# One product per weight block for both batches, and layer two's weights converted later, in an attention and two-expert-layer kernel

### What is the reference?

```python
# x (2, 11456, 128); inducing (32, 128); w1 (8, 128, 1024), w2 (8, 1024, 128) in each of two MoE layers
h   = mab(I, x)            # per batch: 32 inducing points attend to all points
att = mab(x, h)            # every point attends to the 32 rows of its batch's h

# MoE 1 on att (22912 rows)
xn = x / (norm(x) + 1e-6); en = expert_emb / (norm(expert_emb) + 1e-6)
logits = xn @ en.T / tau
out[row] = gate * (relu(x[row] @ w1[e]) @ w2[e])      # e = argmax(logits), gate = softmax(logits)[e]

# MoE 2 on the output of MoE 1
logits = x @ w_gate + modality_bias[modality_id]
out[row] = gate * (relu(x[row] @ w1[e]) @ w2[e])      # e = argmax(logits)
```

### What does the change do?

- G: one product per half of an expert's w1 gives the rows of both batches at once (16 products of 128x512 in place of 32). Its output rows are h of batch 0 twice, then h of batch 1 twice; after the split these are high and low of batch 0, high and low of batch 1 in G's first half. DMAs between parts of SBUF, in four groups, copy batch 1's 64 rows to both partition halves of G's second half (`move`) and batch 0's onto the partitions that batch 1's had (`repeat`). The rows of G now go high, low, high, low over E4T's high, high, low, low only after these copies; `g_spread` counts them, and TensorE waits for it before layer one.
- The scores of chunks 0, 1 and 2 and the first router of chunks 0 and 1 are issued among G's products and splits (`PE_EARLY`, `ACT_EARLY`, `DVE_EARLY`), and only steps -2 and -1 of the filling are left.
- The first four blocks of layer one's w1 are loaded near the end of the first stage, the other four during G. W1B is no longer loaded and split in the first stage, but loaded from the ScalarE queue after it; two experts are split behind G and three in each of steps -2 and -1, by ScalarE and VectorE (`up_weights`). W2B is loaded from the ScalarE queue too and split by GpSimd (`convert_down`, as W2A) between its tasks of steps -3 to -1. TensorE waits for both behind step -1.
- In steps -2 and -1 the small tasks are spread over the eight units of layer one (`spread`).

```diff
...
@@ -233,7 +237,16 @@
-        W1B_FROM = 3
+        NG = 2 * NE
+        GROUP = 4
+        def w1b_raw(e):
+            return w2raw[:, e + 2, :] if e + 2 < NE else spare[:, e + 2 - NE, :]
+        def w2b_raw(e):
+            return W2Braw[:, e + 1, :] if e + 1 < NE else spare[:, 2, :]
...
@@ -270,6 +283,10 @@
+        def spread(tasks, first):
+            return {first + k: [task for u in (2 * k, 2 * k + 1) for task in tasks.get(u, ())] for k in range(NF)}
         def e_slot(eng, p):
...
@@ -298,6 +315,16 @@
         modw = modality_id.bitcast(i32).rearrange("(n w) -> n w", w=2)
+        W1B_EARLY = 2
+        ACT_EARLY = {4: (4,), 9: (8,), 11: (11,)}
+        DVE_EARLY = {2: (2, 3, 4), 8: (5, 6), 9: (7,), 10: (8, 9), 12: (10,), 13: (11, 12)}
+        PE_EARLY = {4: (1,), 7: (5,), 11: (8,)}
+        def up_weights(c):
+            n = (NE - W1B_EARLY) // 2
+            return [(NF + 2 + 2 * k, W1B_EARLY + (c + 2) * n + k) for k in range(n)]
         def high_low(eng, kind, dst, e, a):
...
@@ -323,10 +350,10 @@
-            def load_w1b(e):
+            def load_w1a(e):
                 if e >= 4:
-                    sp.wait_ge(s["w_lo_ready"], e - 3)
-                sp.dma_start(wraw[:, e % 4, :], w1b[e, :, :]).then_inc(s[f"w1b_loaded{e % 4}"], 16)
+                    sp.wait_ge(s["g_product"], 2 * (e - 3))
+                sp.dma_start(wraw[:, e % 4, :], w1a[e, :, :]).then_inc(s[f"w1a_loaded{e % 4}"], 16)
...
@@ -351,10 +378,8 @@
                     load_w2a(q + 2)
-                if 0 <= q + 2 - W1B_FROM < NE:
-                    load_w1b(q + 2 - W1B_FROM)
-            for slot in range(XT_N):
-                sp.wait_ge(s[f"x_stored{slot}"], 16 * len(range(slot, NQ, XT_N)))
+                if q >= NQ - 4:
+                    load_w1a(q - (NQ - 4))
...
@@ -389,27 +414,50 @@
                     loadm(c + 1)
-                if c >= 1:
+                if not isinstance(c, int) or c >= 1:
                     store(c - 1)
-            sp_step(-4)
-            for e in range(NE):
-                if e < 2:
-                    sp.wait_ge(s["w_lo_ready"], e + 5)
-                else:
-                    sp.wait_ge(s["g_product"], 4 * (e - 1))
-                sp.dma_start(stage[:, e % 2, :], w1a[e, :, :]).then_inc(s[f"w_loaded{e % 2}"], 16)
-                if e < 2:
-                    sp.wait_ge(s["w_lo_ready"], e + 7)
-                else:
-                    sp.wait_ge(s["w2b_lo_ready"], e - 1)
-                sp.dma_start(w2s[:, e % 2, :].rearrange("p (f c) -> p f c", c=C), w2b[e, :, :].rearrange("(f p) c -> p f c", p=P)).then_inc(
-                    s[f"w2b_loaded{e % 2}"], 16)
+            def group(a, g, rows):
+                return a[rows, bass.ds(g * GROUP * 512, GROUP * 512)]
+            def move(g):
+                sp.wait_ge(s["g_ready"], NB + GROUP * (g + 1))
+                for rows in (slice(0, P // 2), slice(P // 2, P)):
+                    sp.dma_start(group(G[:, NE * F:GSZ], g, rows), group(G, g, slice(P // 2, P))).then_inc(
+                        s[f"g_moved{g}"], 16)
+            def repeat(g):
+                sp.wait_ge(s[f"g_moved{g}"], 32)
+                sp.dma_start(group(G, g, slice(P // 2, P)), group(G, g, slice(0, P // 2))).then_inc(s["g_spread"], 16)
+            for slot in range(XT_N):
+                sp.wait_ge(s[f"x_stored{slot}"], 16 * len(range(slot, NQ, XT_N)))
+            load(0)
+            sp.wait_ge(s["chunk_scores"], 1)
+            load(1)
+            turn(0)
+            load_w1a(4)
+            load_w1a(5)
+            move(0)
+            load_w1a(6)
+            load_w1a(7)
+            sp.wait_ge(s["chunk_scores"], 2)
+            load(2)
+            move(1)
+            repeat(0)
+            turn(1)
+            move(2)
+            repeat(1)
+            move(3)
+            repeat(2)
+            repeat(3)
+            loadm(0)
             sp.sem_inc(s["out_free"], 1)
-            for c in range(-3, NCH):
+            turn(2)
+            sp.wait_ge(s["chunk_scores"], 3)
+            load(3)
+            for c in range(0, NCH):
                 sp_step(c)
...
@@ -479,7 +527,17 @@
-            def gp_step(c):
+            def convert_down(e):
+                hi, lo, a = high_low(gp, "w2", W2B, e, w2b_raw(e))
+                gp.wait_ge(s[f"w2b_loaded{e // 2}"], 32)
+                nc.gpsimd.tensor_scalar(w2b_raw(e), w2b_raw(e), S_W, None, ALU.mult).then_inc(s["w2b_steps"], 1)
+                gp.wait_ge(s["w2b_steps"], 3 * e + 1)
+                nc.gpsimd.tensor_copy(hi, a).then_inc(s["w2b_steps"], 1)
+                gp.wait_ge(s["w2b_steps"], 3 * e + 2)
+                nc.gpsimd.tensor_tensor(lo, a, hi, ALU.subtract).then_inc(s["w2b_steps"], 1)
+                gp.wait_ge(s["w2b_steps"], 3 * e + 3)
+            def gp_step(c, between=((), ())):
                 l2, l1, ry, rx, xq = parts(c)
...
@@ -492,6 +550,8 @@
                                             E4[0:TQ, :, 0:2, :], ALU.subtract).then_inc(s["e4_ready"], 1)
+                for e in between[0]:
+                    convert_down(e)
                 if ry:
...
@@ -515,8 +575,15 @@
                         s["norm_ready"], 1)
-            all_steps(gp, gp_step)
+                for e in between[1]:
+                    convert_down(e)
+            gp_step(-3, ((0,), (1,)))
+            def pool_step(c):
+                gp_step(c, {-2: ((2,), (3,)), -1: ((4,), (5, 6, 7))}.get(c, ((), ())) if isinstance(c, int) else ((), ()))
+            all_steps(gp, pool_step)
...
@@ -546,9 +613,10 @@
             def high_up(e):
-                act.wait_ge(s[f"w1b_loaded{e % 4}"], 16 * (e // 4 + 1))
-                act.wait_ge(s["w2a_steps"], 3 * (e + 1))
-                hi, _lo, a = high_low(act, "w1", W1B, e, wraw[:, e % 4, :])
+                act.wait_ge(s[f"w1b_loaded{e // 2}"], 32)
+                if e >= 2:
+                    act.wait_ge(s["w_lo_ready"], e - 1)
+                hi, _lo, a = high_low(act, "w1", W1B, e, w1b_raw(e))
                 nc.scalar.activation(hi, a, ACT.Copy, scale=S_W).then_inc(s["w_hi_ready"], 1)
...
@@ -568,15 +636,22 @@
                     high_points(g)
-                if 0 <= q - W1B_FROM < NE:
-                    high_up(q - W1B_FROM)
             copy_points(NQ - 1)
...
-            for k in range(NB + 4 * NE):
+            for slot in range(XT_N):
+                act.wait_ge(s[f"x_stored{slot}"], 16 * len(range(slot, NQ, XT_N)))
+            for e in range(NE):
+                act.dma_start(w2b_raw(e).rearrange("p (f c) -> p f c", c=C),
+                              w2b[e, :, :].rearrange("(f p) c -> p f c", p=P)).then_inc(s[f"w2b_loaded{e // 2}"], 16)
+            act.wait_ge(s["w2a_steps"], 3 * NE)
+            for e in range(NE):
+                act.dma_start(w1b_raw(e), w1b[e, :, :]).then_inc(s[f"w1b_loaded{e // 2}"], 16)
+            def high_g(k):
                 act.wait_ge(s["g_product"] if k >= NB else s["pe_setup_steps"], k + 1 - NB if k >= NB else PT_H4 + k)
...
@@ -584,12 +659,6 @@
                 nc.scalar.activation(hi, product, ACT.Copy).then_inc(s["g_hi_ready"], 1)
-                if k >= NB and (k - NB) % 4 == 3:
-                    e = (k - NB) // 4
-                    act.wait_ge(s[f"w2b_loaded{e % 2}"], 16 * (e // 2 + 1))
-                    hi, _lo, a = high_low(act, "w2", W2B, e, w2s[:, e % 2, :])
-                    nc.scalar.activation(hi, a, ACT.Copy, scale=S_W).then_inc(s["w2b_hi_ready"], 1)
-            act.wait_ge(s["pads_cleared"], 1)
...
@@ -657,9 +732,13 @@
                 def tasks(after):
-                    return {4: [squares] if rx else [],
-                            8: [lexps] if rx or ry else [], 10: [lambda: yt(after())] if l2 else [],
-                            11: [exps] if xq else [], 15: [result] if l2 else []}
+                    tk = {4: [squares] if rx else [],
+                          8: [lexps] if rx or ry else [], 10: [lambda: yt(after())] if l2 else [],
+                          11: [exps] if xq else [], 15: [result] if l2 else []}
+                    return tk if l2 or not l1 else with_weights(spread(tk, NF), c)
+                if during is not None:
+                    return tasks(None)
...
@@ -700,6 +779,15 @@
             act.sem_inc(s["result_ready"], 1)
+            one, two = act_step(-4, True), act_step(-3, True)
+            run(one, [11])
+            for k in range(NB + NG):
+                high_g(k)
+                run(two, ACT_EARLY.get(k - NB, ()))
+            act.wait_ge(s["pads_cleared"], 1)
+            load_flags(-3)
+            for e in range(W1B_EARLY):
+                high_up(e)
             all_steps(act, act_step)
...
@@ -796,8 +884,6 @@
                     keep_twice(q)
-                if 0 <= q - W1B_FROM < NE:
-                    low_up(q - W1B_FROM)
                 if q == 0:
...
@@ -838,26 +924,20 @@
             link(nc.vector.tensor_copy(HT[:, :], SM[:, 0:NB * M]))
```

(114 more changed lines are left out.)

### What did one profiled run look like?

The page is one execution under the profiler, slowest core; times in us unless marked ns, Lnnn a source line. Parts: engine busy times, 40 slices in busy tenths (PEclk is TensorE's granted clock), DMA queues, the critical chain, the costliest instruction groups (busy, mean ns, idle before and its releaser), DMA issues.

```text
span 1064.9 us, 27216 instructions
## 1 busy us (share of the span) xinstructions
PE 982.6 (92%) x6367; PEld 496.1 (47%) x6367; DVE 759.4 (71%) x2221; ACT 672.7 (63%) x1622; POOL 202.8 (19%) x437
## 2 busy tenths in 40 slices
PE   7677827999999999999999999999999999999886
PEld 5454312454444545445444454444444444444443
DVE  5675945677786777867778677786777867778554
ACT  5553723566666666666666666666666666666553
POOL 6870011111111111111111111111111111111100
PEclk9886958899999999999999999999999999999999
DMA  9995711001101011010110101101011010110000
GB/s 339 387 393 185 237 31 33 26 24 39 34 24 49 24 39 34 24 49 24 39 34 24 49 24 39 34 24 49 24 40 33 24 49 25 40 32 24 18 22 21
DMA packets 66552, 70.99 MB, mean 67 GB/s; under 512 B 33326, under 2 KB 55638, under 8 KB 65225
## 3 DMA queue, kind: packets, MB, share of 16 engines
q1 hardware_dynamic: 66505, 70.41, 21.3%
HBM read 40.81 MB, written 23.55 MB: 60 GB/s over the span
## 4 chain that ended last, share of the span: by engine, by line
PE 86%; DMA 5%; DVE 4%; issue 3%; ACT 2%; POOL 0%; SPq 0%; ACTq 0%; DVEq 0%; POOLq 0%
PE y L1295 45%; PE up L1318 23%; PE up L1308 7%; DMA GW<-in_x 3%; PE y L1372 2%; PE up L1234 1%; PE TB L1334 1%; PE TB L1358 1%; PE SM L1346 1%; DMA wraw<-in_moe_w 1%; PE SM L1366 1%; DVE GW L728 1%; PE up L1155 1%; DVE hlo L878 1%; DMA E4T<-E 1%
## 5 line engine op out<-in xcount | busy, mean ns | idle before, releaser
L878 DVE SCALAR_TENSOR_TENSOR hlo<-up,hhi 128x500 f16<-128x500 f32 x736 | 493.9, 672 | 170.7 <-ACT hhi L606 168.0
L606 ACT ACTIVATE hhi<-up 128x500 f16<-128x500 f32 x736 | 424.2, 583 | 170.3 <-PE up L1318 84.2
L1318 PE MATMUL up<-ytb,W1B 128*128 (+1 forms) x1104 | 276.1, 380 | 11.9 <-issue 11.6
L1295 PE MATMUL y<-hhi,W2A 128*128 128x500 f16 x736 | 218.2, 378 | 10.5 <-DVE hlo L878 5.5
L1295 PE MATMUL y<-hhi,GW 128*128 128x500 f16 x736 | 214.9, 373 | 0.4 <-DVE hlo L878 0.4
L1318 PEld LDWEIGHTS up<-ytb,W1B 128*128 x1104 | 108.6, 99 | 148.5 <-issue 39.7
L1308 PE MATMUL up<-E4T,GW 128*128 (+1 forms) x368 | 139.4, 382 | 0.0
L1295 PE MATMUL y<-hlo,W2A 128*128 128x500 f16 x368 | 138.8, 377 | 0.0
L1295 PE MATMUL y<-hlo,GW 128*128 128x500 f16 x368 | 137.4, 373 | 0.0
L1295 PEld LDWEIGHTS y<-hhi,W2A 128*128 x736 | 68.2, 98 | 93.1 <-issue 46.2
L516 POOL TENSOR_TENSOR st<-ss,root 125x4 f32<-125x4 f32 x46 | 46.8, 1018 | 250.8 <-ACT TB L632 250.8
(11 more groups left out here) (164 smaller groups left out, 1021.0 us busy)
## 6 DMA issues: line engine op xcount, KB each, us to landing
wraw<-in_moe_w SPq DMA_DIRECT2D x24, 512.0 KB, 5.0
xth<-x_turned SPq DMA_DIRECT2D x46, 250.0 KB, 2.8
out<-yout SPq DMA_DIRECT2D x46, 250.0 KB
GW<-in_x SPq DMA_DIRECT2D x10, 1024.0 KB, 10.2
x_turned<-GW SPq DMA_DIRECT2D x10, 1000.0 KB, 9.4
W1B<-in_moe_w SPq DMA_DIRECT2D x8, 512.0 KB, 11.5
x_turned<-GW SPq DMA_DIRECT2D x2, 750.0 KB, 7.0
GW<-in_x SPq DMA_DIRECT2D x1, 768.0 KB, 10.0
```

Source lines behind the costliest of these rows:

```text
L606: nc.scalar.activation(hhi[:, (u % UP) * CT:(u % UP + 1) * CT], ups[u % UP][:, 0:CT], ACT.Relu).then_inc(s["hi_done"], 1)
L878: nc.vector.scalar_tensor_tensor(hlo[:, o:o + CT], ups[u % UP][:, 0:CT], 0.0, hhi[:, o:o + CT], ALU.max, ALU.subtract).then_inc(s["lo_done ...
L1295: ins = mm(y[:, 0:CT], W[:, bass.ds(woff + (fb * 2 * C + o), C)], h[:, k * CT:(k + 1) * CT], start=opens and fb == 0 and n == 0, stop=fb = ...
L1318: ins = mm(ups[k][:, 0:CT], W1B[:, bass.ds(woff + (wl * F + fb * P), P)], ytb[:, bass.ds(yoff + yl * CW, CT)], start=n == 0, stop=n == 2)
```

### How long did it take before?

| | |
|---|---|
| median of three runs | 1066.23 us (1062.35 to 1068.05) |
| span of the profiled execution | 1064.9 us |
| TensorE matmul busy | 982.6 us (92%) |
| VectorE busy | 759.4 us (71%) |
| ScalarE busy | 672.7 us (63%) |
| GpSimd busy | 202.8 us (19%) |
| first stage, to the last load of x and store of x_turned | 0 to about 91 us; DMA share 0.93 over 0 to 100 us |
| h and the small products from it | about 91 to 100.4 us |
| G (L1234, L586, L854) and W2B (L591, L859) | 100.4 to about 137.6 us |
| filling (steps -4 to -1) | about 136.3 to 188.2 us |
| from 190 to 1000 us | TensorE busy 99%; one chunk each 19.0 us |

### What was expected?

TensorE's waiting before step 0 was the bound: layer one at 100 - 8 + 18 + 4 + 6 = 120 us plus 32 us of steps put step 0 at 152, 36 us earlier: 1066 - 36 = 1030 us, range 1019 to 1044.

### Faster or slower?

Slower: a run takes 1.2% more time than it did.

The changed kernel takes 1077.47 us (median of four runs, 1075.89 to 1082.21) against 1066.43 for the kernel before: ratio 1.0123, 95% interval 1.0105 to 1.0141. (Ratios here are of the means of the runs that were not profiled; the two medians give 1.0104.) Its profiled execution has a span of 1074.8 us.

A forecast was written before the change was run, and what follows sets the result against it.

The forecast's parts named there:

- The first stage does get shorter without W1B: First stage: 4 MB of W1B leave its load chain, eight splits fall away, and h comes some 8 us earlier.
- the way in which it was said that the time could end slower: Before step 0: slow late weights and copies, GpSimd delaying E and norms, lose 40 us: 1072 us; chance of slower 0.02.
- Step 0 was forecast at 152 us: End of filling: step 0 at 152 us in place of 188.22, 36 us earlier.
- layer one at 120 us: Behind G: layer one begins at about 100 - 8 + 18 + 4 + 6 = 120 us, where it was 156.12.
- 18 us for sixteen products: G: sixteen products, with the early tasks among them, take about 18 us.
- 4 for the last blocks: G: the wait for the last four blocks takes 4 us.
- 6 for the copies: End of G: the last copies take 6 us before layer one.
- the two filling steps at 32 us: Steps -2 and -1: 32 us together as before, hardly shorter with the weight splits among them.
- the splits that the prediction did think of: Steps -2 and -1: weight splits among them, so the steps will hardly be shorter than 32 us.
- GpSimd done at about 150 us: Rival bound before step 0: 6.2 us per expert, eight times 49 us, from about 93 us, plus E and waits.
- G goes at the pace of its weights: G's loop: paced by weights landing in 4.68 us, called twice the 1.73 us that two products need.

### Why the prediction of 1030 us was wrong

**What was right.** The first stage does get shorter without W1B: G's first product came at 92.95 us in place of 100.44, 7.5 us where 8 were forecast. From step 0 to the end the time is the same (876.7 us before, 877.8 after). And the way in which it was said that the time could end slower, with late weights and copies that go slowly and GpSimd in the way of the filling, at 1072 us, is the one that came, at 1077.5 us; it had been given a chance of 0.02.

Step 0 was forecast at 152 us and came at 197.0. Of these 45 us, 22.7 arise before layer one and 22.3 in the two filling steps.

**The step that failed first: layer one at 120 us.** The prediction added 18 us for sixteen products, 4 for the last blocks and 6 for the copies. Measured from first product to layer one are 142.71 - 92.95 = 49.8 us in place of 28. It left out that ScalarE has to issue the sixteen late loads before it makes the first exponentials and the high parts of G: it stood in them from 85.8 to 102.7 us, up to 2.45 us for one, and TensorE waited 7.1 us for its splits. It had no term for E's transpose, which takes 2.4 us at the median of the kernel's 46 and here needed 10.0 us with the late weights in flight, while TensorE in its order held G's products behind the router that wants it (5.6 us). And the copies took 9.4 us of TensorE's time, where 6 were forecast.

**The main cause of the outcome** is the place of those late loads: 8 MB of weights, sixteen blocks of which only two were wanted before 120 us, were all issued between 86 and 103 us, ahead of the transpose, the last blocks of w1 and the copies, which were wanted at once. With nothing but these loads put in the order of need the kernel took 1064.0 us in place of 1077.5, the same as before the change within the measurement (ratio 0.9985, 0.9963 to 1.0007), and layer one began at 125.1 us. With GpSimd issuing them all at once in ScalarE's stead it took 1072.8 us, so ScalarE's standing in its issues is some 3 to 5 us of it, a difference at the edge of the measurement, and the rest goes with the loads being in flight so early, whoever issues them. Against the forecast of 1030 us the place of the loads is 13 of 47 us; most of the others lie in the two filling steps and in the wait for the copies.

**The second step that failed: the two filling steps at 32 us.** They took 54.3 us. That they would keep their old length rested on no row, since the conversions, the splits and the spreading were new in them. With the small tasks ahead of the pass again the kernel took 1070.7 us (6.8 us less); with one conversion moved earlier it took 1072.5 (4.9 less). Moving all splits of W1B out of the steps changed nothing (1077.7 us; the first step took 24.4 us with no split and 23.9 with three), so the splits that the prediction did think of are not the cause. One part of it is shown by the first of these runs: spread over the units, the norm, ranks and flags are waited for by VectorE between two units, and a wait there holds the units. Another is that GpSimd's conversions run beside VectorE: with all of them moved behind the last of its tasks the first of the two steps took 21.0 us in place of 23.9 (and the kernel 1102.0 us, since all of them then stand ahead of step 0).

**The third: GpSimd done at about 150 us.** Its work was sized well, 6.2 us an expert, but its time was not. It began at 103 us in place of 93, behind the exponentials that ScalarE made late, and it executes in order: from 103 to 193 us it was idle for 31 us in waits for exponentials and squares. The longest, 12.60 us, was for squares that TensorE could feed only behind layer one's first products, which waited for the copies of G. The late start and the waits are 41 of the 43 us by which it was late. Its timeline in the changed kernel:

```profile
116.61 1.04 POOL L576 TENSOR_TENSOR st<-ss,root 125x4 f32<-125x4 f32 x1 [6.23 <-ACT TB L707]
...
128.29 0.40 POOL L547 CAST E<-ex 125x256 f16<-125x256 f32 x1 [4.56 <-ACT ex L722]
...
148.10 1.05 POOL L576 TENSOR_TENSOR st<-ss,root 125x4 f32<-125x4 f32 x1 [12.60 <-ACT TB L707]
...
157.50 0.89 POOL L547 CAST E<-ex 125x256 f16<-125x256 f32 x1 [2.28 <-ACT ex L722]
...
171.93 1.04 POOL L576 TENSOR_TENSOR st<-ss,root 125x4 f32<-125x4 f32 x1 [5.12 <-ACT TB L707]
...
190.70 2.12 POOL L537 TENSOR_TENSOR GW<-spare,GW 128x1024 f16<-128x1024 f32 x1
```

The number in each bracket is the idle time: 6.23, 4.56, 12.60, 2.28, 5.12 us. The bound was therefore not work divided by rate, but the last norm (171.9 us) and the three conversions behind it, 192.84 us. TensorE's own work of the last filling step ended at 190.4 us, so GpSimd by itself held step 0 for only 2.4 us.

**The halved products, which the change is named for, brought nothing.** The prediction said that G goes at the pace of its weights, and set the 4.68 us in which a block lands against 1.73 us for two products (that is 2.7 times, not twice). But a block serves four products, which took 3.7 us, and in the kernel before TensorE waited only 2.0 us in all for weights during G. Products and loads came out close to each other there, and halving the products alone leaves the loads: in the kernel before with the single product and its copies alone the time was 1072.6 us against 1065.5, 0.5% slower, with 36.4 us for G's products in place of 34.4. In the best kernels, with loads in order, the 32 products without copies and the 16 with copies had step 0 at 172.04 and 172.24 us, and took 1049.8 and 1054.2 us (1.4% and 0.9% below the kernel before).

What stays open: how the 22 us of the two steps divide exactly between a router that now stands behind layer one's first product (2.4 us), waits, conversions beside VectorE and lower clock (granted 0.64 and 0.63 there, 0.77 in the same steps before), since the edits that act on one move the others.

### What carries over to other kernels?

When weights are moved from an early stage to "later", fix their place in the queues by when they are wanted, and keep them out of flight while a short transfer on the critical path (a transpose, a copy) is due; here that place alone was worth 13.4 us. Don't let an engine whose result is next on the path issue a batch of loads. For an in-order engine, add up the waits between its tasks, not the work: a bound of work over rate was 43 us too early here. And price the copies that a cheaper product needs at their time to land beside other traffic.

### What did the runs show of the hardware?

- **Issuing loads can hold the issuing engine for long, and not every load of the same size costs the same.** ScalarE's sixteen issues of 512 KB took 17 us: 0.41 and 0.60 us for the first two blocks of W2B, 1.28 to 2.45 us for the other six, 1.68 us for the first block of W1B and 0.45 us for each of the last seven. The DMA engines were as full for the cheap ones (share 1.18 from 98 to 103 us) as for the dear ones (1.03 from 86 to 98 us), so their being full does not explain it by itself. A block of W2B is read in 1024 rows of 512 bytes and a block of W1B in 128 rows of 4 KB; whether the number of pieces or what already stood in the queue made the difference, no run here separates. GpSimd's sixteen issues took 11.6 us in the run that moved them there (83.2 to 94.8 us).
- **A transpose by DMA lands late in a crowd although nothing was issued just ahead of it on its own queue.** 2.4 us at the median of the changed kernel, 10.0 us beside what was left of ScalarE's 8 MB on another queue (SyncE, which issues the transpose, had issued nothing for 13 us), 11.6 us beside 5 MB on GpSimd's. The Trainium skill, page "DMA: Bandwidth & Descriptors", section "Queues, rings and completion order", says that each DMA engine goes round between the queues it has work for, packet by packet; by that a short transfer is slowed by others, and the trace agrees.
- **Copies within SBUF are slow for their size.** Two of 256 KB took 3.85 us with no load beside them but another such copy in part (0.52 MB in 3.85 us are 136 GB/s), one 2.84 us, and two 6.3 to 6.6 us beside loads.
- **GpSimd and VectorE hold each other up in some instructions.** The ranks' instruction took 2.18 us beside a conversion and 0.23 us without; the conversion's first part took 3.77 us in place of 2.77 beside a split on VectorE. VectorE's unit instruction, which reads one operand from PSUM, stayed at 0.67 us. The Trainium skill, page "GPSIMD Engine Reference", section "Key points", says that the two share their interfaces to SBUF and collide when VectorE reads two SBUF inputs or runs in a 2-port mode; the trace agrees with it on both sides (ranks and split read two SBUF inputs).
- **Step 0 starts 2.4 to 4.8 us after the last thing that TensorE waited for or did.** 4.79 us before, 4.18 us after, 4.1 to 4.5 us in the runs where GpSimd was last, 2.4 to 4.2 us in the others; nothing that the profile shows fills it. Gaps of the same kind stand ahead of the last steps (12.1 us in four of them in one run, 6.8 us in another), so a step 0 that is earlier does not give its whole gain to the time.
